# An attention scan riding on two feed-forward layers: the order of VectorE and ScalarE work at the end of each step

**Profile.** One profiled execution on the slowest core, in us unless ns is written; L12 is line 12 of the kernel. 1 busy time (PEld: TensorE's weight loads), 2 busy tenths in 40 slices (PEclk: granted clock), 3 DMA queues, 4 the chain that ended last, 5 costly groups with the idle time before them and its releaser, 6 DMA issues.

```text
span 972.8 us, 25407 instructions
## 1 busy us (share of the span) xinstructions
PE 926.9 (95%) x11104; PEld 900.5 (93%) x11104; DVE 542.1 (56%) x907; ACT 478.9 (49%) x922; POOL 67.4 (7%) x82
## 2 busy tenths in 40 slices
PE   4589999999999999999999999999999999999998
PEld 3479889989899899898999999999999999999998
DVE  8878586586675765865854443434434344334333
ACT  4556746637546557456365764333333333333332
POOL 1260000000000000000000641000000000000000
PEclk9789999999999999999999999999999999999999
DMA  5552211221302212112005520000000000000000
GB/s 169 122 155 75 57 51 27 56 52 27 88 20 54 77 26 57 51 26 57 27 3 190 206 65 1 25 1 25 0 24 0 24 0 16 9 0 25 1 25 25
DMA packets 15726, 47.15 MB, mean 48 GB/s; under 512 B 2864, under 2 KB 6832, under 8 KB 15632
## 3 DMA queue, kind: packets, MB, share of 16 engines
q1 hardware_dynamic: 13536, 40.45, 14.6%
q0 software_dynamic: 1616, 4.89, 1.8%
q10 hardware_dynamic: 480, 0.40, 0.2%
HBM read 35.70 MB, written 8.85 MB: 46 GB/s over the span
## 4 chain that ended last, share of the span: by engine, by line
PE 81%; DVE 7%; ACT 5%; issue 4%; DMA 2%; SPq 0%; POOL 0%; DVEq 0%; ACTq 0%; POOLq 0%
PE psum L1324 37%; PE psum L1337 36%; PE psum L1095 3%; DVE faded L825 1%; DVE gate L859 1%; DVE state L828 1%; DMA x_raw<-x_y 1%; PE psum L1056 1%; PE psum L1172 1%; ACT arena L443 1%; ACT arena L445 1%; PE psum L1137 1%; ACT expo L531 1%; DVE arena L746 1%; DVE arena L752 1%
## 5 line engine op out<-in xcount | busy, mean ns | idle before, releaser
L1324 PE MATMUL psum<-x_hi,w_split 128*128 128x384 f32 x1536 | 391.7, 336 | 0.0
L1337 PE MATMUL psum<-g_hi,w_split 128*128 128x384 f32 x1536 | 390.6, 335 | 0.0
L1324 PEld LDWEIGHTS psum<-x_hi,w_split 128*128 128x128 f32 x1536 | 278.7, 189 | 0.0
L1337 PEld LDWEIGHTS psum<-g_hi,w_split 128*128 128x128 f32 x1536 | 278.0, 188 | 0.0
L1324 PE MATMUL psum<-x_lo,w_split 128*128 128x384 f32 x768 | 261.7, 341 | 8.6 <-DVE x_lo L846 4.4
L1337 PE MATMUL psum<-g_lo,w_split 128*128 128x384 f32 x768 | 260.7, 339 | 2.1 <-issue 1.8
L540 ACT ACTIVATE g_hi<-gate 128x384 fp32r<-128x384 f32 x256 | 134.6, 526 | 185.9 <-DVE gate L859 103.1
L864 DVE TENSOR_TENSOR g_lo<-gate,g_hi 128x384 fp32r<-128x384 f32 x256 | 143.3, 560 | 126.1 <-ACT g_hi L540 126.0
L857 DVE TENSOR_TENSOR gate<-expo,psum 128x384 f32<-128x384 f32 x128 | 70.9, 554 | 160.0 <-ACT expo L536 160.0
L1324 PEld LDWEIGHTS psum<-x_lo,w_split 128*128 128x128 f32 x768 | 144.6, 188 | 12.3 <-issue 10.5
L1337 PEld LDWEIGHTS psum<-g_lo,w_split 128*128 128x128 f32 x768 | 144.4, 188 | 4.5 <-issue 2.6
(11 more groups left out here) (98 smaller groups left out, 484.0 us busy)
## 6 DMA issues: line engine op xcount, KB each, us to landing
v_sb<-v_tokens_dram SPq DMA_DIRECT2D x8, 576.0 KB, 3.9
arena<-w_channels_dram SPq DMA_DIRECT2D x14, 288.0 KB, 5.1
arena<-k_channels_dram SPq DMA_DIRECT2D x14, 288.0 KB, 4.6
arena<-r_channels_dram SPq DMA_DIRECT2D x14, 288.0 KB, 4.7
x_scratch<-x_y SPq DMA_DIRECT2D x7, 576.0 KB, 3.6
arena<-x_scratch SPq DMA_DIRECT2D x1, 4032.0 KB, 13.6
blocks<-weights_dram SPq DMA_DIRECT2D x9, 384.0 KB, 3.2
arena<-weights_dram SPq DMA_DIRECT2D x7, 384.0 KB, 3.6
```

Of the source, the lines that this page charges most:

```text
L1324: mm = pe.matmul(hidden(f), w_tile(f, lo, m * P), xx, start=n == 0, stop=n == 3 * KT - 1)
L1337: mm = pe.matmul(acc(to, m), w_tile(f, lo, (KT + m) * P), gg, start=f == 0 and n == 0, stop=f == NF - 1 and n == 2)
```

**Old kernel.**

- time, median of 3 runs: 970.83 us (970.83 to 972.15)
- profiled execution: its time / its span: 974.64 us / 972.8 us
- TensorE (PE) busy: 926.9 us, 95%
- VectorE (DVE) busy: 542.1 us, 56%
- ScalarE (ACT) busy: 478.9 us, 49%
- PE busy, 120 to 480 us (riding steps), per 60 us: 58.50, 57.55, 58.19, 57.71, 58.17, 57.70 us
- DVE busy, the same: 42.08, 40.31, 39.59, 43.63, 40.33, 39.90 us
- PE busy, 540 to 970 us (second layer): 429.76 of 430.00 us

**Reference program.**

```python
def _attn_ref(r, k, v, w, u):            # B, H, S, D = 4, 8, 768, 48
    for t in range(S):
        cur = np.einsum('bhd,bhe->bhde', u[None] * kt, vt)
        y[:, :, t] = np.einsum('bhd,bhde->bhe', rt, state + cur)
        state = wt[:, :, :, None] * state + np.einsum('bhd,bhe->bhde', kt, vt)

def _moe_ref(x, w_in, w_out):            # 3072 tokens, 384 -> 2048 -> 384
    h = x @ w_in
    g = np.where(h > 0.0, h, np.exp(np.minimum(h, 0.0)) - 1.0)
    return g @ w_out

def _moe2_ref(x, w_in, w_out):
    h = x @ w_in
    return (h * (1.0 / (1.0 + np.exp(-1.702 * h)))) @ w_out

def reference(...):
    x = attn_out.transpose(0, 2, 1, 3).reshape(3072, 384)
    return _moe2_ref(_moe_ref(x, ...), ...)
```

**Patch.** In ScalarE's and VectorE's step, the evacuation of group g - 1 at the start of a step becomes the evacuation of group g at the end of the step before, between the high (or low) half of the next group's tile 0 and that of its tile 1. The copies of y stand before tile 13's gate instead of after it. The split of x stands inside tile 14's gate: after the exponential on ScalarE, after the gate itself on VectorE. On VectorE the first updates of r and k stand directly behind tile 15 and the next group's gate 0, ahead of the masked copies; the second masked copy stands behind the next group's gate 1. TensorE's program is not changed.

```diff
--- before.py
+++ after.py
@@ -574,8 +574,6 @@
                         if is_first(g) and f in after:
                             w1_high(after[f])
 
-                    if type(g) is not int or g > 0:
-                        evacuate(g - 1)
                     for f in range(2, 8 + s):
                         whole(g, f)
                         higher(f)
@@ -600,18 +598,21 @@
                     if more:
                         for pair in range(2):
                             bonus_k(i + 1, pair)
-                    whole(g, 13 + s)
                     y_copy(i, 0)
                     y_copy(i, 2)
-                    whole(g, 14 + s)
+                    whole(g, 13 + s)
+                    elu(g, 14 + s)
                     split(g + 1, 1 - q)
+                    gate_hi(g, 14 + s)
                     if more:
                         for u in range(U):
                             bonus_r(i + 1, u)
                     for f in range(15 + s, NF):
                         whole(g, f)
-                    for f in range(2):
-                        whole(g + 1, f)
+                    whole(g + 1, 0)
+                    elu(g + 1, 1)
+                    evacuate(g)
+                    gate_hi(g + 1, 1)
 
                 def group(g, q, swap=False, store_wait=None, last_two=False, late_swap=False, last=False):
 
@@ -694,7 +695,6 @@
                     step(b * 2 + 1, b * 2, 0)
                 step(STEPS - 2, STEPS - 3, 1)
                 step(STEPS - 1, STEPS - 2, 0, more=False)
-                evacuate(KEPT - 1)
                 group(KEPT, 1, swap=True)
                 group(GROUPS, 0, late_swap=True)
                 group(GROUPS + 1, 1)
@@ -894,8 +894,6 @@
                             for f in fs:
                                 w1_low(f)
 
-                    if not is_first(g):
-                        evacuate(g - 1)
                     for f in range(2, 2 + s):
                         whole(g, f)
                     gated(g, 2 + s)
@@ -937,20 +935,24 @@
                     if more:
                         for m in range(6):
                             tree(i + 1, m)
+                    y_copy(i)
                     whole(g, 13 + s)
-                    y_copy(i)
-                    whole(g, 14 + s)
+                    gated(g, 14 + s)
                     split(g + 1, 1 - q)
+                    gate_lo(g, 14 + s)
                     for f in range(15 + s, NF):
                         whole(g, f)
-                    whole(g + 1, 0)
                     if more:
+                        grow_r(i + 1, 1)
+                    gated(g + 1, 0)
+                    if more:
+                        grow_k(i + 1, 1)
                         pick_diag(i + 1, 0)
-                        grow_r(i + 1, 1)
-                        pick_diag(i + 1, 1)
+                    gate_lo(g + 1, 0)
+                    evacuate(g)
                     gated(g + 1, 1)
                     if more:
-                        grow_k(i + 1, 1)
+                        pick_diag(i + 1, 1)
                     gate_lo(g + 1, 1)
 
                 def group(g, q, swap=False, store_wait=None, last=False):
```

**Estimate beforehand.** The prediction took TensorE, busy 95% of the span, to bound the kernel, so only its idle time could return. Waits of 11.6 us less 2 us of new wait gave about 9.5 us: 961.5 us, range 958.5 to 967.

**Outcome.** Change in run time: -1.1%.

The changed kernel takes 961.25 us (median of 6 runs, 958.5 to 966.06) against 972.01 us (970.83 to 975.04, 6 runs): ratio 0.9891, 95% interval 0.9871 to 0.9911. In a later session, beside other kernels, it took 959.63 us against 970.88 us, the same ratio.

The account below looks back on a forecast made before the run.

Parts of the forecast that it names:

- The ceiling of 11.6 us: TensorE's step boundaries: removable waits of 5.4 us before level 1, 4.4 us for x_lo, 1.8 us before the first down-projection.
- About 0.25 us of each such gap comes with any change to small matmuls: Six gaps before level 1: 0.25 us of each stays, so 5.4 of 6.9 us can go.
- That wait goes whole: Next group's first up-projection: gap transfers start about 2 us sooner, x_lo is needed about 1 us sooner, so 4.4 us go.
- The 2 us of new wait at level 2: Before level 2: the second k update's 1.5 us slack is used up, adding 0 to 0.5 us a step, about 2 us.
- the sum of about 9.5 us: Whole kernel: 11.6 us of waits removed less 2 us of new wait, about 9.5 us gained.
- the level-1 term: TensorE's wait before level 1 for the update of k: 5.4 us of 6.9 us can go.
- The other side, given 974 us: VectorE, burdened earlier, delays gates and levels 2 to 5; each step loses 0.5 us more than it gains; slower: 0.05.

**Why the prediction was right.**

Predicted were 961.5 us, and 961.25 us were measured. That the two meet within 0.25 us is luck: the prediction started from 970.83 us, the median of 3 runs, where 6 runs give 972.01 us, so the gain was taken for about 9.3 us and measured as 10.8 us. The main cause is that TensorE, which does the same matmuls in both kernels, no longer stands idle at the end of each step: over five steps its idle time fell from 10.6 to 1.6 us while its busy time stayed at 322 us. Point by point:

- **The ceiling of 11.6 us, from three waits in six boundaries.** The mechanism was right. The wait ahead of level 1 (6.9 us) is 0.2 us, the one ahead of the first down-projection (given as 1.8 us; 2.2 us with another row of it) is 0, the one of the next group's first up-projection for the low half of x, x_lo (4.4 us), is 1.6 us. In all 11.7 us of waits went.
- **"About 0.25 us of each such gap comes with any change to small matmuls", 1.5 us taken off the level-1 wait.** Wrong: the row it was read from is one of weight loads, and the loads for level 1 still show 0.25 us of idle time in the changed kernel where TensorE's matmuls show none. Of the 6.9 us 6.7 us went, not 5.4 us.
- **"That wait goes whole", of x_lo.** Wrong in size: 1.6 us stayed. The transfers that fill x_raw's gaps were issued sooner, but closer behind the load of r, and took 3.3 us instead of 1.9 us. With half of r issued behind them they took 1.9 us again, the wait was 0, and the kernel took 956.59 us. The Trainium skill ("DMA: Bandwidth & Descriptors", section "Two DMAs through the same engine are not ordered") says that descriptors within one queue of one DMA engine start in order. The three transfers that SyncE issues behind the load, 3.6 us instead of 1.9 us, fit that, but the three from GpSimd's own queue took 3.3 us instead of 1.8 us, so order within a queue is not the whole cause. The rest of the cause is not shown.
- **The 2 us of new wait at level 2.** They did not come. The slack between the second update of k and level 2 was used up as reckoned, from 1.5 us to 0.1 us at one boundary, but no further. Against the sum of about 9.5 us these 2 us and the 1.3 us of the level-1 term were given too little, and 1.6 us of x_lo too much; errors of opposite sign keep the sum near.
- **The early updates of r and k are what makes the rest work.** The prediction counted three waits as if each part returned its own. They don't add. Alone, the copy and split of x made the kernel 6.0 us slower, the evacuation 8.7 us slower, and only the updates 4.8 us faster: a sum of 9.9 us slower, where all three together are 10.8 us faster. Each of the first two made TensorE wait longer for the same late update of k: the first because TensorE came sooner, the second because VectorE's 1.03 us of evacuation stood ahead of that update. The prediction was right because it put the update of k over 1 us ahead of TensorE (1.47 us at the boundary read), not because its terms are separate gains.
- **The other side, given 974 us.** I named as its cause that VectorE gets late. The changed kernel without the early updates is that case: 980.4 us, more than the waits alone give. What the prediction lacked is the clock: behind waits of 1.6 to 2.5 us ahead of level 1 TensorE's clock fell to 1.2 GHz for about 3.4 us, at three to five of six boundaries, in this kernel and in the two with only the x part or only the evacuation moved, and 4.2 to 4.6 us of extra busy time in five steps came from this. In the profiles of before and of the changed kernel no 10 us window from 80 us on, up to the end of the riding steps, shows it.
- **What each part is worth in the changed kernel**, read by leaving it out and setting each kernel against before of its own session: the early updates of r and k 20.7 us, falls of the clock included; the early evacuation 5.7 us; the earlier copy of y with the split of x inside tile 14's gate 2.6 us, at the limit of what can be told apart. Of these two the copy is what counts (2.9 us), and the split gives nothing that can be told apart (0.3 us, and with the sign against it).

**What to carry to other kernels.**

When one engine is nearly full and waits on another in order, list what stands between the last release and what it waits for, and put that first: masked copies and evacuations can go behind it, and into stretches in which the helper engine itself waits. Don't price parts of a reordering one by one from the waits they end: a part that moves the full engine forward only lengthens the next wait if that one's releaser is not moved too. And when a transfer is issued sooner, look at what was issued just before it, on any queue; splitting the large load around the small transfer gave 3.0 us here.

**What the runs showed of the hardware.**

Waits of only 1.57 to 1.60 us, followed by about 1 us of small matmuls (96 in 1.05 to 1.22 us) and up to 0.35 us of idle time, were enough for the granted clock to fall from 2.4 to 1.2 GHz for about 3.4 us at three boundaries; at three others of the same run waits of the same length were not. With waits ahead of level 1 of up to 1.2 us (the kernel before) no fall was seen at six boundaries, with 1.6 us there were three in six, with 2.1 us three in six, and with 2.5 us five in six. A fall added 1.5, 1.4 and 1.1 us of busy time on average (4.6 us in three, 4.2 us in three, 4.4 us in four). It cost less behind the longer waits, where the low stretch fell in part on level 1, whose small matmuls slowed only from 1.05 to 1.51 us.

Six small transfers of 24 KB took a median 1.9 us when 576 KB of loads had been issued 3.4 to 4.1 us earlier, and 3.3 us when they had been issued 1.3 to 1.9 us earlier. With only 288 KB issued that shortly before, they took 1.9 us. The three that GpSimd issues on its own queue were slowed as well, from 1.8 to 3.3 us, so a queue of its own did not spare them.
